# Keeping TensorE fed through the routing, and three reorderings, in an attention and mixture-of-experts kernel

## The diff under test

Five things are done. Eight unread matmuls follow the last attention logits, four follow the ranks' matmuls, and the seven ahead of the gates' matmuls become twelve. The first expert's transposed tokens are copied as two halves, and the first block's matmuls wait for each half. In ScalarE's list the first expert's output copy (`y_out(0)`) moves behind the high parts of the weight block that is three blocks ahead. In the first step of the second mixture the low part of half of w2 moves from after the step to the middle of it.

```diff
             def x_high(e):
                 act.wait_ge(xt_mm, e + 1)
-                act.activation(xT_r[0][:, :, :], ps[:, 0, :].rearrange("p (a c) -> p a c", a=KD), ACT.Copy).then_inc(xt_hi, 1)
+                for c in range(0, KD, KD if e else 2):
+                    n = KD if e else 2
+                    act.activation(xT_r[0][:, c:c + n, :], ps[:, 0, c * P:(c + n) * P].rearrange("p (a c) -> p a c", a=n),
+                                   ACT.Copy).then_inc(xt_hi, 1)
...
-                if b == blocks.index(("B", 1, 1)):
-                    y_out(0)
                 if b + 3 < NBL:
                     act.wait_ge(blk, b)
                     piece_loaded(act, b + 3)
                     for x in range(2):
                         piece_high(b + 3, x)
+                if b == blocks.index(("B", 1, 1)):
+                    y_out(0)
...
             def x_low(e):
-                dve.wait_ge(xt_hi, e + 1)
+                dve.wait_ge(xt_hi, e + 2)
...
-            def step(m, half, b):
+            def step(m, half, b, begin=False):
...
                 for f in range(2):
                     hidden(part[:, 0, f, :], f, 0, 1 + f)
+                if begin:
+                    w2_low(0, 0, 0, 1)
                 for f in range(2):
                     add(6, 0, f, 4)
...
                     if begin:
-                        step(m, half, 0)
-                        w2_low(0, 0, 0, 1)
+                        step(m, half, 0, True)
                         w2_low(0, 0, 1, 0)
...
                 logits(NB - 1, 1)
+                unread(8)
...
             mm.then_inc(rk_done, 1)
+            for x in range(4):
+                pe.matmul(ps[:, 7, :].rearrange("p (a c) -> p a c", c=P), ones_b[:, :],
+                          ones_b[:, :].unsqueeze(1).broadcast_to([P, 4, P]), start=True, stop=True)
...
-            for x in range(7):
+            for x in range(12):
                 pe.matmul(ps[:, 7, :], ones_b[:, :], onehot[:, 0:4, :], start=True, stop=True)
             pe.wait_ge(og_done, 1)
...
                 if kind == "A":
-                    pe.wait_ge(xt_hi, e + 1)
+                    pe.wait_ge(xt_hi, e + 2 if b else 1)
...
                     for c in range(4):
+                        if b == 0 and x == 0 and c == 2:
+                            pe.wait_ge(xt_hi, 2)
```

## The program it belongs to

```python
x = attention(q, k, v)            # banded: 8 global keys, 96 local; B=2, H=8, S=768, D=64
x = x.reshape(1536, 512)
# first mixture: one expert of 8 for each token with x @ w_skip > 0
e_idx = argmax(xc @ w_gate, axis=1); gate_w = softmax(...)[e_idx]
y[mask] = gate_w[mask, None] * (relu(xc[mask] @ w1[e]) @ w2[e])      # e = 0..7
x[do_compute] = xc + y
# second mixture: all 4 experts for all tokens
p = domain_probs / (domain_probs.sum(-1, keepdims=True) + 1e-09)
out = sum(p[:, e:e+1] * (relu(x @ w1[e]) @ w2[e]) for e in range(4)) # w1: 512x1024, w2: 1024x512
```

## Where the time went without the edit

| what | value |
|---|---|
| time, median of 3 runs | 750.98 us (750.78 to 751.98) |
| the profiled execution's own time | 751.0 us |
| its span | 749.2 us |
| TensorE (PE) busy | 733.0 us, 98% |
| VectorE (DVE) busy | 462.2 us, 62% |
| ScalarE (ACT) busy | 325.6 us, 43% |
| chain that ended last: TensorE's share | 95% |
| granted TensorE clock, 129 to 130 us | 1.00 (PE busy 0.00 us) |
| granted TensorE clock, 130 to 131 us | 0.70 (PE busy 0.02 us) |
| granted TensorE clock, each microsecond from 131 to 137 us | 0.50 |
| granted TensorE clock, 137 to 138 us | 0.89 |
| granted TensorE clock, 138 to 139 us | 1.00 |

### One profiled run, no edit

One profiled execution on the slowest core, in us unless ns is written; L12 is line 12 of the kernel. 1 busy time (PEld: TensorE's weight loads), 2 busy tenths in 40 slices (PEclk: granted clock), 3 DMA queues, 4 the chain that ended last, 5 costly groups with the idle time before them and its releaser, 6 DMA issues.

```text
span 749.2 us, 11233 instructions
## 1 busy us (share of the span) xinstructions
PE 733.0 (98%) x4164; PEld 647.0 (86%) x4165; DVE 462.2 (62%) x923; ACT 325.6 (43%) x585; POOL 86.6 (12%) x123
## 2 busy tenths in 40 slices
PE   7999998899999999999999999999999999999996
PEld 4999997687888889989899898998989989899895
DVE  6776776899999876544742752654474275365442
ACT  4666665579888535223331340421432234043130
POOL 4101000217246400000000000000000000000203
PEclk9999999899999999999999999999999999999999
DMA  9879951699996110300110030030011002000102
GB/s 157 172 174 279 256 165 44 210 387 380 368 299 110 50 57 1 113 0 1 57 56 1 1 114 1 0 113 0 0 56 56 0 18 94 0 1 0 56 28 84
DMA packets 85970, 74.12 MB, mean 99 GB/s; under 512 B 52642, under 2 KB 58788, under 8 KB 85924
## 3 DMA queue, kind: packets, MB, share of 16 engines
q1 hardware_dynamic: 81924, 64.97, 28.6%
q0 software_dynamic: 3456, 8.43, 4.3%
q10 hardware_dynamic: 544, 0.13, 0.1%
HBM read 67.19 MB, written 6.33 MB: 98 GB/s over the span
## 4 chain that ended last, share of the span: by engine, by line
PE 95%; DVE 2%; issue 1%; ACT 1%; DMA 0%; POOLq 0%; POOL 0%; DVEq 0%; SPq 0%
PE ps L2198 34%; PE ps L2164 31%; PE ps L2058 12%; PE ps L1864 3%; PE ps L1873 3%; PE ps L1889 3%; PE ps L1888 2%; PE ps L1838 2%; PE ps L1907 1%; PE ps L2033 1%; PE ps L1897 1%; PE ps L2027 0%; DMA nn_i<-in_n_local 0%; PE ps L2107 0%; DVE w2s L1549 0%
## 5 line engine op out<-in xcount | busy, mean ns | idle before, releaser
L2164 PE MATMUL ps<-xs,w1s 128*128 128x384 f32 x1344 | 237.1, 335 | 0.4 <-DVE xs_f L1707 0.4
L2164 PEld LDWEIGHTS ps<-xs,w1s 128*128 128x128 f32 x1344 | 233.5, 188 | 2.8 <-DVE xs_f L1707 0.7
L2198 PE MATMUL ps<-w2s,h_hi 128*128 128x512 f32 x760 | 234.5, 390 | 0.0
L2198 PEld LDWEIGHTS ps<-w2s,h_hi 128*128 128x128 f32 x760 | 142.2, 188 | 28.9
L2198 PE MATMUL ps<-w2s,h_lo 128*128 128x512 f32 x380 | 148.2, 390 | 0.0
L1753 DVE SCALAR_TENSOR_TENSOR X<-ps,prn,X 128x512 f32<-128x512 f32 x84 | 63.1, 751 | 121.7 <-PE ps L2198 121.3
L1118 ACT ACTIVATE shared<-ps 128x384 f32<-128x384 f32 x94 | 45.2, 488 | 183.6 <-PE ps L2164 183.6
L1724 DVE TENSOR_TENSOR shared<-ps,shared 128x384 f32<-128x384 f32 x96 | 52.3, 556 | 92.9 <-ACT shared L1118 69.8
L2198 PEld LDWEIGHTS ps<-w2s,h_lo 128*128 128x128 f32 x380 | 71.3, 188 | 14.9
L903 POOL DMA_INDIRECT out<-X,dst_i x12 | 11.6, 968 | 479.8 <-DVE X L1753 479.8
L1121 ACT ACTIVATE h_hi<-shared 128x384 fp32r<-128x384 f32 x96 | 49.7, 525 | 35.9 <-DVE shared L1724 35.9
(11 more groups left out here) (198 smaller groups left out, 840.0 us busy)
## 6 DMA issues: line engine op xcount, KB each, us to landing
ring<-in_moe_w SPq DMA_DIRECT2D x24, 1024.0 KB, 13.7
raw<-in_moe_w SPq DMA_DIRECT2D x16, 1024.0 KB, 5.2
shared<-in_moe_w SPq DMA_DIRECT2D x8, 1024.0 KB, 15.2
X<-in_v SPq DMA_DIRECT2D x16, 192.0 KB, 2.9
ys_d<-X SPq DMA_DIRECT2D x8, 384.0 KB, 3.3
X<-in_k SPq DMA_DIRECT2D x14, 192.0 KB, 4.0
shared<-in_q SPq DMA_DIRECT2D x14, 192.0 KB, 4.2
X<-in_v SPq DMA_DIRECT2D x16, 96.0 KB, 3.0
```

Source lines behind the costliest of these rows:

```text
L2164: mm = pe.matmul(out_, w1s[:, wp, WI[name], c, f * P:(f + 1) * P], xs[:, 3 * b:3 * b + 3, xp, XI[name], c, :], start=(not onto and x == 0 ...
L2198: mm = pe.matmul(ps[:, 6 + k % 2, :], h_, w2s[:, wp, c, :], start=(x == 0 and c == 0), stop=(x == 2 and c == 3))
```

## Measured

The kernel needs nearly the same time, 0.34% less.

The changed kernel takes 748.59 us (median of 8 executions, 748.52 to 749.88); the kernel before, beside it, 751.14 us (750.78 to 751.98). The ratio is 0.9966 with a 95% interval of 0.9958 to 0.9975: the change makes it faster by 2.55 us, 0.34%. The forecast was 748.9 us, between 748.1 and 750.3.

A forecast was written before the change was run, and what follows sets the result against it. The prediction took TensorE, busy 98% of the span, to bound the kernel. Its terms, 0.4 + 0.1 + 0.5 + 1.1 = 2.1 us, gave 748.9 us, between 748.1 and 750.3.

The forecast's parts named there:

- TensorE bounds the kernel, and what it gains it keeps: Whole kernel: TensorE is busy 98% of the span; only shortening its gaps or the routing's chain moves the end.
- The earlier low part of w2: Second mixture's first step: second low part ready about 1.17 us sooner, last pair near 260.6 instead of 261.74; 1.1 us kept.
- The output copy: ScalarE's list: first expert's output copy waits 3.08 us, TensorE stands 0.51 us; moved back, the wait costs nothing; 0.5 us.
- The clock: Routing, 131 to 137 us: eight unread matmuls hold the clock at 1.00; the gather of tokens starts about 0.4 us earlier.
- a shorter last pair of the token table: Routing: counted with the ranks' faster matmuls toward the gather of tokens starting about 0.4 us earlier; no separate size.
- the row of 2.58 us: Routing, ahead of the gates: six unread matmuls took 2.58 us before; twelve at full speed, 2.6 us, should fit there.
- The halves: First tokens' copy, 0.60 us: TensorE can begin some 0.25 us sooner, but VectorE's list is full behind it; 0.1 us counted.
- The way to no gain: Routing: clock falls during token table's small matmuls; twelve unread take 5.2 us, delaying gates and transposes about 3 us; some 752.5 us.

## Review

### Why the prediction was right

The forecast was a sum of four terms, 0.4 us from the routing's clock, 0.1 us from halving the first tokens' copy, 0.5 us from moving the first expert's output copy and 1.1 us from the earlier low part of w2: 748.9 us. The kernel took 748.59 us, 2.55 us below the 751.14 us of before. The main causes of the gain are the two waits taken off TensorE, 1.03 us at the output copy and 1.14 us at w2; the clock gives 0.1 to 0.3 us by the traces, the halves nothing. Each part put in alone lowered the median by 1.30 us (output copy), 0.76 us (w2), 0.50 us (clock) and 0.05 us (halves), 2.61 us together. That the sum of 2.1 us came so near is partly luck: one term was 0.5 us too small, two were too large by 0.1 to 0.2 us.

**TensorE bounds the kernel, and what it gains it keeps: right.** From the transposes at 184.51 us to those at 239.79 us (times of the kernel before) both kernels take 55.28 us, and a lead goes through unchanged.

**The earlier low part of w2, forecast 1.1 us: right.** With this edit alone the stretch from the first output tile to the transposes behind it shrank from 4.17 to 3.03 us. The forecast counted from the start of one matmul group to the start of the next; adding the two stops that the profile names, 0.45 and 0.40 us, would have given 0.85 us. A price that was not foreseen did not matter: the moved subtraction took 1.75 us instead of 1.22 us, in the stretch in which GpSimd was subtracting too. VectorE had had 0.91 and 0.78 us of idle time just behind that place, which took it up. Another subtraction of VectorE's, of 128x384 elements (`h_lo`), took up to 1.09 us in that stretch and 0.55 us after it, in both kernels. The Trainium skill, "GPSIMD Engine Reference", section 1 (Specifications), says that GpSimd shares its interfaces to SBUF, the on-chip memory, with VectorE and contends with VectorE instructions that have two inputs there; the rows agree, though no run here took GpSimd's work away to show it.

**The output copy, forecast 0.5 us: the mechanism right, the size half of what it was.** Moved alone it gave 1.03 us in its stage (28.91 to 27.88 us; the kernel took 749.95 us against 751.25 us). The term was the stop named by the profile, 0.51 us at 172.25 us. Two things were missing. First, from the start of the transposes at 171.14 us to that block were 1.11 us where 0.36 us is usual in both kernels: 0.75 us. The named stop is shorter because it is counted from the end of the transposes' record, 0.60 us after their start, and in the usual case the next block has started 0.24 us before that end. Second, the wait ran on: ScalarE's list was still late, the next tokens' copy began only at 174.98 us, and the block on them started 0.58 us behind its transposes instead of 0.36 us. That the wait for the positions was the cause was shown from the other side: with the positions worked out one block earlier and the copy left in place, the same stage took 27.88 us and the kernel 749.92 us.

**The clock, forecast 0.4 us: right that it holds, too large in the trace.** The mean granted clock of the span was 0.991 to 0.995 in all 116 executions without the eight unread matmuls in TensorE's gap, and 0.996 or more in 48 of 49 with them. With the unread matmuls alone the routing stage shrank by 0.21 us, in the changed kernel by 0.27 us, in a second profile of it by 0.13 us. The ranks' matmuls went from 0.74 to 0.50 us and not to 0.4. The forecast also counted on a shorter last pair of the token table, and that gave nothing: from VectorE's first one-hot table to the copy of the result were 1.96 us at either clock, and the 24 small matmuls took 2.00 and 1.99 us. The twelve unread matmuls did fit, in 2.75 us; the row of 2.58 us that the forecast set them against shows six matmuls where the program has seven. The median of the kernel with this edit alone fell by 0.50 us (751.25 to 750.75 us), because the kernel before also has executions in which the clock comes back late: of 63 timed with the experiments, the 33 with a mean granted clock of 0.991 or 0.992 took 751.24 to 752.12 us, the 30 with 0.993 or more 750.83 to 751.25 us.

**The halves, forecast 0.1 us: nothing.** Copying the first tokens in two halves starts the first block 0.27 us earlier, and TensorE then waits that much longer for low parts from VectorE, which is busy without a break from 144 to 160 us. Alone they took 751.2 us against 751.25 us. The forecast named this limit and still credited 0.1 us.

**The way to no gain: real, but only in some executions, and cheaper.** It was that the clock falls all the same, and the twelve unread matmuls, at half speed, hold up gates and transposes by about 3 us. It happened with the twelve put in alone: 752.58 us, 1.34 us above before. It was cheaper than forecast because the clock was back at about 138.8 us, so that the last of the twelve ran at full speed: they took 4.56 us and not 5.2 us. With the eight and four unread matmuls ahead of them the changed kernel had one execution of 8 (749.88 us) and one of 5 (749.80 us) above the rest by 1.1 to 1.3 us. In a near relative of it with the same twelve (copy not halved, some of the positions' steps later), such an execution was profiled: the clock fell at about 134.3 us and the first transposes started 1.04 us late.

### What to carry to other kernels

Price a stop from start to start of the bounding engine's instructions and follow the late engine's list until it has caught up; the named idle time gave 0.51 us where 1.03 us were to be had. An earlier start is worth nothing as long as another engine hands over the next operand at its own pace: the halved copy won 0.27 us and lost 0.27 us. Matmuls that only fill a gap must also fit at the lower clock: seven matmuls of 512 columns fit ahead of the gates at either speed, twelve fit at full speed alone and cost 1.0 us when it was lost. The five between them bought nothing: with seven the changed kernel took 748.72 us, with twelve the same.

### What the runs showed of the hardware that was not expected

The moment at which the clock falls differs between executions of the same instructions. In six profiles of kernels without the added unread matmuls behind the logits, TensorE did nothing for 2 us, from 129.0 to 129.3 us on. The granted clock fell at 130.4 us in the kernel before, but at 129.3 us in the kernel with w2's low part earlier and at 129.0 us, when the gap had only begun, in the one with the positions earlier; it fell at 131.4, 131.6 and 131.9 us, when the gap was over, in those with the halves, the moved copy and the twelve alone. (Each moment is worked out from the mean clock of its one-microsecond stretch, between 1.00 and 0.50.) So the clock was lost around the gap in all six, but the gap did not set the moment. The clock came back between 137.2 and 139.5 us. Where it came back late, the four unread matmuls behind the gates took 1.76 us instead of 1.02 us and the first transposes started at 139.62 us instead of 138.78 us. That is 0.84 us, most of the kernel's spread of 750.88 to 752.02 us over 33 executions, and it is why the trace's stages, and not two medians, settle terms of some tenths here. The Trainium skill, "TensorE: Matmul & The Clock Gate", section "What's actually happening", has the clock at one of two levels and the chip's observation running freely, so that the transition varies, by 500 ns either way, with how the kernel falls into it. The rows agree on the levels and on the varying, but the measured moments lie farther apart: 2.9 us from the first fall to the last (129.0 to 131.9 us) and 2.3 us for the return.

The other unexpected thing is that the clock also fell in executions in which TensorE had hardly been idle: at 134.3 and 134.4 us, behind 24 matmuls of 8 columns in 2 us, and once at 128.9 us, behind the small logits' matmuls. TensorE's busy share reads 1.00 in the microsecond before the first two and 0.85 in that of the last, so a TensorE that the profile calls busy can still lose its clock. The eight unread matmuls only start at 128.9 us and cannot prevent a fall at that moment; with them it was seen in one of eight profiles, and falls between 129 and 132 us in none.
